# Spreading a set of input transforms over eight slots, and two neighbouring moves, in a fused attention and expert kernel

**Trace summary.** How to read it: one execution, slowest core, us unless ns; L and a number is a source line. 1 busy time by engine, 2 the same in 40 slices (tenths; PEclk the granted TensorE clock), 3 DMA queues, 4 the chain that set the end, 5 groups by cost and what they waited for, 6 DMA issues and landing times.

```text
span 663.3 us, 10568 instructions
## 1 busy us (share of the span) xinstructions
PE 642.0 (97%) x3904; PEld 571.0 (86%) x3904; DVE 408.6 (62%) x799; ACT 333.0 (50%) x831; POOL 277.7 (42%) x277
## 2 busy tenths in 40 slices
PE   7999999986899999999999999999999999999997
PEld 6888888976789898898899988988899999999996
DVE  7655553884662535533547324446988888889896
ACT  6987553434221234311244211336778787877774
POOL 5784222088330279310488100226632566642221
PEclk9999999997899999999999999999999999999999
DMA  9814200022100022200012100011350000001011
GB/s 311 264 64 139 70 1 1 1 77 82 64 33 1 2 93 65 69 28 0 33 65 107 53 1 1 33 64 48 95 208 0 1 1 0 1 1 47 1 49 47
DMA packets 19612, 36.88 MB, mean 56 GB/s; under 512 B 3240, under 2 KB 4264, under 8 KB 19560
## 3 DMA queue, kind: packets, MB, share of 16 engines
q1 hardware_dynamic: 19560, 36.20, 16.2%
HBM read 33.84 MB, written 2.36 MB: 55 GB/s over the span
## 4 chain that ended last, share of the span: by engine, by line
PE 82%; DVE 6%; ACT 5%; POOL 2%; issue 2%; DMA 1%; POOLq 0%; ACTq 0%; DVEq 0%
PE ps_o L672 33%; PE ps_h L593 20%; PE ps_h L651 13%; PE ps_q L651 5%; PE ps_a L672 5%; PE ps_b L672 2%; ACT scratch L785 2%; PE ps_a L529 1%; DVE stage L1128 1%; POOL w_lo L1431 1%; PE ps_o L563 1%; DVE t_stage L1128 1%; DMA raw<-in_weights 1%; ACT scratch L795 0%; PE ps_b L563 0%
## 5 line engine op out<-in xcount | busy, mean ns | idle before, releaser
L672 PE MATMUL ps_o<-w_hi,h_hi 128*128 128x512 f32 x360 | 143.4, 398 | 1.8 <-DVE acc L1113 1.5
L672 PE MATMUL ps_o<-w_hi,h_lo 128*128 128x512 f32 x360 | 143.0, 397 | 0.0
L672 PE MATMUL ps_o<-w_lo,h_hi 128*128 128x512 f32 x360 | 142.4, 396 | 0.0
L1431 POOL TENSOR_TENSOR w_lo<-raw,w_hi 128x512 fp32r<-128x512 f32 x32 | 41.4, 1319 | 165.2 <-ACT w_hi L839 165.2
L593 PE MATMUL ps_h<-x_hi,w_hi 128*128 128x384 f32 (+1 forms) x320 | 104.6, 327 | 1.8 <-DVE h_lo L1101 1.8
L593 PE MATMUL ps_h<-x_lo,w_hi 128*128 128x384 f32 (+1 forms) x320 | 102.4, 320 | 0.0
L593 PE MATMUL ps_h<-x_hi,w_lo 128*128 128x384 f32 (+1 forms) x320 | 102.2, 319 | 0.0
L1445 POOL TENSOR_TENSOR h_lo<-rational,h_hi 128x384 fp32r<-128x384 f32 x47 | 47.7, 1014 | 110.8 <-ACT h_hi L1021 110.8
L672 PEld LDWEIGHTS ps_o<-w_hi,h_lo 128*128 128x128 f32 x360 | 67.7, 188 | 16.2
L1201 DVE TENSOR_TENSOR stage<-ps_h,stage 128x320 f32<-128x320 f32 (+1 forms) x72 | 32.7, 455 | 77.2 <-PE ps_h L651 77.0
L672 PEld LDWEIGHTS ps_o<-w_hi,h_hi 128*128 128x128 f32 x360 | 67.9, 189 | 13.4 <-issue 1.8
(11 more groups left out here) (154 smaller groups left out, 1449.1 us busy)
## 6 DMA issues: line engine op xcount, KB each, us to landing
raw<-in_weights SPq DMA_DIRECT2D x24, 512.0 KB, 3.6
raw<-in_weights SPq DMA_DIRECT2D x32, 256.0 KB, 2.6
raw_last<-in_weights SPq DMA_DIRECT2D x16, 256.0 KB, 5.8
scratch<-in_qk_dil SPq DMA_DIRECT2D x8, 352.0 KB, 5.2
scratch<-in_qk_plain SPq DMA_DIRECT2D x8, 304.0 KB, 4.2
out_t<-acc SPq DMA_DIRECT2D x9, 256.0 KB, 2.1
scratch<-in_v_dil SPq DMA_DIRECT2D x8, 208.0 KB
scratch<-in_v_plain SPq DMA_DIRECT2D x8, 192.0 KB, 4.0
```

The costliest lines, as they stand in the source:

```text
L672: last = nc.tensor.matmul(sum_bank(k, t), h[:, cols], w[:, f, :], start=f == 0 and i == 0, stop=f == FC - 1 and i == 2)
L1431: last = nc.gpsimd.tensor_tensor(w1_lo[:, 2 * p + c].rearrange("p a b -> p (a b)"), raw1[:, c], w1_hi[:, 2 * p + c].rearrange("p a b -> p ...
```

**Old kernel.**

| | before |
| --- | --- |
| median of 3 runs | 663.82 us (663.78 to 664.22) |
| the profiled execution | 665.08 us |
| its span in the profile | 663.3 us |
| TensorE busy | 642.0 us (97%) |
| VectorE, ScalarE, POOL busy | 408.6, 333.0, 277.7 us |
| mean granted clock of TensorE | 0.992 |
| share of the chain that ended last | PE 82%, DVE 6%, ACT 5% |

**Task.**

```python
p = domain_probs / (domain_probs.sum(-1, keepdims=True) + 1e-09)
for e in range(4):                       # moe_w1 (4,512,1024), moe_w2 (4,1024,512)
    h = np.maximum(x @ w1[e], 0.0)
    out += p[:, e:e + 1] * (h @ w2[e])
...
h = x @ w_in                             # x is that out; w_in (512,2048)
P = a[0] + a[1] * h + a[2] * h2 + a[3] * h3
Q = 1.0 + np.abs(b[0]) * np.abs(h) + np.abs(b[1]) * h2
g = P / (Q + 1e-06)
return g @ w_out                         # (2048,512)
```

**Patch.** Three things move; nothing is added or removed.

1. `transform` is cut in a first half (T1, T3, T2: up to six operations) and a second (T4 and the low parts), and a table `T_STEPS` gives the halves of each slot of group 3: slots 0 to 5 have them, 6 and 7 have none. The casts of ScalarE follow the same table. `transform_t1` and its casts and low parts go from both in p = 1 (made) and both in p = 2 (cast, low) to one by one in p = 1, 2 and p = 2, 3 of group 4.
2. Of expert 1's weights, `high_pair` 0, 1, 2 stood in slots 2, 4, 6 and 3 in p = 0. Now 0 and 1 stand in slots 5 and 7, and 2 and 3 at the ends of p = 0 and p = 1 of group 4. `high_w2` of blocks 0 to 3 leaves slots 5 to 7: blocks 0, 1 go behind C11 of p = 0, and 2, 3, then 4, 5, then 6, 7 to the ends of p = 0, 1, 2.
3. In the first rational group, `take_sums` goes from f = 2 to f = 1.

```diff
+T_STEPS = (((0, 0, 0), (0, 0, 1)), ((0, 1, 0),), ((0, 1, 1),), ((1, 0, 0), (1, 0, 1)), ((1, 1, 0),), ((1, 1, 1),), (), ())
...
             for f in range(FC):
                 high(UNITS - 1, f)
-                if f % 2 == 0:
-                    g, d = divmod(f // 2, HALF)
-                    for t in ("T1", "T3", "T2", "T4"):
+                for g, d, half in T_STEPS[f]:
+                    for t in ("T4",) if half else ("T1", "T3", "T2"):
                         if (g, t) != (1, "T1"):
                             high_t(T_MADE.index((g, d, t)))
-                if f in (2, 4, 6):
-                    high_pair(1, f // 2 - 1)
-                if f == 5:
-                    high_w2(1, 0)
-                if f >= 5:
-                    high_w2(1, f - 4)
+                if f in (5, 7):
+                    high_pair(1, (f - 5) // 2)
...
-                    if is_first(k) and p == 0:
+                    if is_first(k) and p == 0 and e > 1:
                         high_pair(e, FP - 1)
+                    if k == START[1] and p == 0:
+                        for c in (0, 1):
+                            high_w2(1, c)
...
+                    if k == START[1] and p < 2:
+                        high_pair(1, p + 2)
+                    if k == START[1] and p < 3:
+                        for c in (2 * p + 2, 2 * p + 3):
+                            high_w2(e, c)
...
-                if f % 2 == 0:
-                    transform(*divmod(f // 2, HALF))
+                for g, d, half in T_STEPS[f]:
+                    transform(g, d, half)
...
-                    if k == START[1] and p == 1:
-                        for d in range(HALF):
-                            transform_t1(d)
-                    if k == START[1] and p == 2:
-                        for d in range(HALF):
-                            low_t(1, d, "T1", t1_stage[:, d, :])
+                    if k == START[1] and p in (2, 3):
+                        low_t(1, p - 2, "T1", t1_stage[:, p - 2, :])
+                    if k == START[1] and p in (1, 2):
+                        transform_t1(p - 1)
...
-                    if f == LAG - 1 and expert_of(k - 1) != MOE:
+                    if f == (1 if k == START[MOE] else LAG - 1) and expert_of(k - 1) != MOE:
                         take_sums(k - 1)
```

More of the change, by code:

```diff
@@ L973, in _ @@
                         high_x2(x2[0])
-                    if k == START[1] and p == 2:
-                        for d in range(HALF):
-                            high_t(T_MADE.index((1, d, "T1")))
+                    if k == START[1] and p >= 2:
+                        high_t(T_MADE.index((1, p - 2, "T1")))
                     high_quarter(k, p, "C21")
                     high_quarter(k, p, "C12")
-                    if is_first(k) and p < 2:
-                        for c in (4, 5) if p == 0 else (6, 7):
+                    if k == START[1] and p < 2:
[3 more added lines that the diff above has]
+                            high_w2(e, c)
+                    if is_first(k) and e > 1 and p < 2:
+                        for c in (2 * p + 4, 2 * p + 5):
                             high_w2(e, c)
@@ L1136, in low_t, with transform @@
                 nc.vector.tensor_tensor(lo, source, hi.bitcast(F32), ALU.subtract).then_inc(t_lo_done, 1)
-            def transform(g, d):
+            def transform(g, d, half):
                 first, second = halves(START[1] + g)
@@ L1142, in transform @@
                 st0, st1, st2 = (stage[:, i, 0:n] for i in range(3))
[L1143 to L1159, removed]
-                nc.vector.tensor_tensor(st2, st2, st1, ALU.subtract).then_inc(t_made, 1)
+                if half == 0:
+                    dve.wait_ge(xa_lo, UNITS * PAIRS)
+                    if (g, d) != (0, 0):
+                        dve.wait_ge(t_lo_done, T_MADE.index((g, d, "T3" if g else "T1")))
+                    add_parts(st0, d, second)
+                    add_parts(st1, d, first)
+                    dve.wait_ge(halves_added, steps[0])
+                    t1 = nc.vector.tensor_tensor(st1, st0, st1, ALU.subtract)
+                    if g == 0:
+                        t1.then_inc(t_made, 1)
+                    else:
+                        t1.then_inc(halves_added, 1)
+                        steps[0] += 1
+                    add_parts(st2, HALF + d, second)
+                    dve.wait_ge(halves_added, steps[0])
+                    nc.vector.tensor_tensor(st0, st2, st0, ALU.subtract).then_inc(t_made, 1)
+                    dve.wait_ge(t_made, T_MADE.index((g, d, "T3")) + 1)
+                    nc.vector.tensor_tensor(st2, st2, st1, ALU.subtract).then_inc(t_made, 1)
+                    return
                 if g == 0:
```

**Outcome.** New time over old: 0.9863, so faster.

The changed kernel takes 655.23 us (median of 4 runs, 655.07 to 655.45), against 664.02 us for the kernel before, measured on the same chip. The ratio is 0.9863, with a 95% interval of 0.9845 to 0.988: 1.4% faster. The prediction was 653.8 with a range of 650.5 to 658.5. The profiled execution of the changed kernel took 655.07 us, with a span of 653.3.

The account below looks back on a forecast made before the run. The prediction took TensorE as the bound, through its waits. Gains of 7.7 (p = 2 earlier), 1.0 (gap at 189.24) and 1.3 (earlier sums) made 10.0 us: 663.82 - 10.0 = 653.8 us, range 650.5 to 658.5.

Parts of the forecast that it names:

- Part 1a: Slot 3 of group 3: a new TensorE wait for take_sums; outer product at 128.5 instead of 126.79, 1.7 us later.
- 1b: Remaining slots of group 3: no wait; high_pair(1,0) starts at 142.2, A11 B11 of p = 0 at 149.7.
- Part 2: Group 4 products: rounds of weight pairs and snapshots behind them set p = 2 at 177.0 against 184.72, 7.7 us earlier.
- The low clock: Behind the 2.5 us gap before A12 B21 of p = 0: matmuls may take double, +1.7, which does not add up.
- The base: Starting time of the sum: profiled execution 665.08, median 1.26 below it, so 663.82 - 10.0 = 653.8 us.
- The price of transform_t1: Group 4, in two places: 1.3 to 3.9 us each, hidden; the 1.0 at 189.24 goes, costs 1 again if cover fails.
- rival C: Contention: low_quarter and transform_t1 slowed beside POOL, waits at 173 and 189 partly return, 656 to 659; 0.24 together with B.
- Part 3: First rational group: earlier take_sums removes the gap at its first outer product; gain 1.3 us, bounds 0.5 to 1.7.
- A: Rival: wait before A12 B21 absent or small, as raw transfer or pair 0 comes earlier; up to 3 us more, 651; 0.14.
- B: Rival: low clock also follows the 1.7 gap or second products wait; +1.5 to 3, 656; 0.24 together with rival C.
- D: Rival: something else was late too, freed time moves to w2_lo or pair_lo in p = 1; 660 to 664; 0.08.
- E: Rival: slower, VectorE and POOL stretch weight-pair rounds to 16, snapshot(4,2) stops TensorE; 667.8 us; 0.04.

Follow-up runs that it names:

- t01_whole: The changed kernel with transform (0,1) in one piece in slot 2 instead of its first half in slot 1: 654.84 us.
- pair0_slot6: The changed kernel with weight pair 0 cast in slot 6 instead of slot 5: 655.64 us.
- snaps_first: The changed kernel with weight pairs 1, 2, 3 and the w2 casts put behind the snapshot of each pair in group 4: 651.31 us.
- t1_together: The changed kernel with both transform_t1 made in p = 1 again, their casts and low parts in p = 2: 659.40 us.
- before_again: The kernel before the change, unchanged, measured and profiled once more: 664.08 us, ratio 0.9998.
- whole_transforms: The changed kernel with all four transforms in one piece in slots 0, 2, 4, 6, as before the change: 651.05 us.
- weights_alone: The kernel before the change with only the moves of weight pairs and w2 casts, transforms whole in slots 0, 2, 4, 6: 657.23 us.
- sums_alone: The kernel before the change with only the earlier take_sums in the first rational group: 662.62 us.
- transforms_alone: The kernel before the change with only the transforms in halves, weight pairs and w2 casts in their old places: 669.24 us.

**Why the prediction was right, and where it was off.**

**Where p = 2 starts: right, step by step.** (Part 1a) The wait at slot 3: outer product at 128.5 foretold, 128.88 seen, 1.56 idle for 1.7. The whole trace of after lies about 0.36 late from its first input transfer on. (1b) pair 0 at 142.2: 142.24. A11 B11 at 149.7: 149.97. (Part 2) Pair 1 at 152.4, snapshot at 154.3, A12 B21 at 154.8: 152.27, 154.06, 154.53. Pair 2 at 162.9, the next snapshot ending at 166.3, A12 B21 at 166.4, p = 2 at 177.0: 163.06, 166.31, 166.52, 177.10. From pair 0 on all of it follows from one length, the round: 10.24 and 10.50 in the earlier trace rows, here 10.03 and 10.79. The first came out 0.2 shorter and the second 0.3 longer than foretold, and that the two nearly cancel at p = 2 is luck; that the rounds set it is not, as t01_whole and pair0_slot6 show.

**The low clock: the wait was smaller than foretold and the clock fell nonetheless.** The gap before A12 B21 was 1.75 in place of 2.5, and the fall behind it cost about as much again: 13.92 from p = 0 to p = 1, where snaps_first, without either, has 10.35. The prediction said of this that it "does not add up", since the next snapshot is set by pair 2. That holds, and t1_together shows it in a trace: with the clock up behind a gap of 1.69, p = 2 starts no earlier. In the other three executions of after the mean clock is 1.000, and their spans are 653.4 to 653.6, none shorter than the one with the low clock. TensorE wanted A12 B21 at 166.5 with the clock down, and the snapshot was done at 166.3.

**The base: off by 1.2.** The sum of 10.0 was right for the profiled execution: 663.3 - 653.3. The step that failed is "the median is 1.26 below it, so 663.82 - 10.0". It treats the 1.26 as something that every kernel has. In before_again, whose profiled execution doesn't have them, they are missing in p = 1, where the gap is 1.07 in place of 2.06 and the clock stays up. The change removes that gap in either case, so against such an execution there was 1.2 less to win. Subtracted from 665.08, the sum gives 655.1; 655.07 was measured. (Why the times of before fall in two groups stays open, as said above; the other 0.2 of the miss is within the spread.) A difference between the profiled execution and the median has a place in the trace, and if the change removes what stands there, it must not be counted twice.

**The price of transform_t1: mis-sized.** The 1.0 for its wait was right in what it promised: the wait at 189 went, and from p = 2 to p = 3 1.1 us are won (14.25 before, 13.15 after). But "if that cover fails it costs 1 again" was not: t1_together shows 3.0 waited and 4.2 in the median, because with the pairs moved POOL subtracts beside the whole of it. The prediction gave a piece up to 3.9 us, and the second took 4.8 (3.37 for the two adds and 1.37 for the subtraction, one behind the other). The price of 1 was that of the trace before, where POOL subtracted beside the first piece and only made its shorter sums beside the second, whose two adds took 1.72 (186.18 to 187.90). So the split of transform_t1, in the prediction one of the small terms, keeps 4.2 of the 8.8 us that the change wins.

**The parts: not told apart.** The prediction priced part 1 at the wait of 1.7 and gave part 2 the whole gain. The direction is right. The size of part 1 is not: against whole_transforms the halves cost 4.2, as they delay pair 0 by 5.7 us and with it every round. And the sentence that low(3,7) "no longer has a transform in front" names a thing that wasn't needed: in weights_alone it has one in front and comes in time. There transform (1,1) starts 4 us earlier (140.91 for 144.96) and meets less of POOL, and no pair stands ahead of the Relu of slot 7 on ScalarE; which of these counts most was not told apart.

**Contention.** The rule that the prediction took from the Trainium skill (page SBUF — State Buffer, section Who interferes with whom), that a VectorE instruction with two SBUF inputs and a GpSimd one that reads SBUF exclude each other, is borne out in weights_alone: 1.36 for two adds that meet POOL in part, 3.37 for two that meet it wholly. The other side of it, low_quarter held in the products (rival C), showed as 0.83 for one operation (L1216 at 170.16, beside POOL) where two took 1.12 (at 174.21, POOL idle), and made TensorE wait nowhere in after. (Rival C set 2.61 against 0.88, but the 0.88 of the earlier trace rows is for two operations of 320 columns; two of 256 took 0.75 alone.)

**Part 3** was 1.3, as foretold, in sums_alone and in after, with 0.65 and 0.63 idle before the second transposition where about 0.8 was foretold.

**Rivals.** A (no wait in the products or a small one, 651) is not what happened, but one of its conditions, pair 0 earlier, is what whole_transforms makes true: 651.05. B did not come: behind the wait at slot 3 the clock stayed at 1.00, and there was no second wait in the products. The one fall came behind A12 B21 of p = 0, where the prediction had allowed for it. C made operations longer, but none of its waits; D and E did not come. That the true time was above the forecast has none of their causes.

**What to carry to other kernels.**

When an engine's queue holds both a short copy that the bottleneck waits for and long casts that wait for somebody else, put the copy first; here that alone gave 3.9 us, and moving only the first cost 1.8, with a later and longer wait. Before cutting a step in halves to get out of another's way, move the other one: the halves cost 4.2 us here (1.8 with the snapshots first), and the gap went without them. And before a sum is made against a median, look for the place at which the profiled execution differs from it.

**What the runs showed of the hardware.**

The granted clock did not follow the length of the gap alone. It fell to 0.50 after 1.75 us idle in the profiled execution of after, and in its three others, whose gaps no trace shows, the mean clock is 1.000; it fell after 2.00 (transforms_alone), 2.04 (pair0_slot6) and 2.06, and stayed at 1.00 after 1.69 and 1.65 in t1_together, and after 1.07 in before_again. Around the same gap of 5.61 the clock fell within 152 to 154 in one execution of before (0.75 there) and was up again at about 160; in another it was still 1.00 there, and the low level lasted past 162. Two executions of t1_together kept a mean clock of 1.000, though the profiled one has a gap of 3.00.

What VectorE and POOL cost each other weighs on one side. Two adds of 256 columns took 0.75 alone and 3.37 beside POOL's subtractions. POOL's pair of subtractions took 2.90 beside transform (1,1), 2.86 and 2.85 beside transform_t1 in after, and 2.51 to 2.56 elsewhere in group 4 of after.
